# Matmuls of ones in TensorE's opening pauses, a new order of engines up to the first tile, and two attention bursts a tile instead of three

### What is the reference?

```python
for c in range(nc):                                   # chunks of 32 queries
    k_ctx = k[:, :, l_start:r_end]                    # 16 keys left, 8 right
    k_full = np.concatenate([mem_k, k_ctx], axis=2)   # 8 memory keys ahead
    scores = scale * np.matmul(q_c, k_full.transpose(0, 1, 3, 2))
    a = np.exp(scores - np.max(scores, axis=-1, keepdims=True))
    out[:, :, c_start:c_end] = np.matmul(a / (np.sum(a, -1, keepdims=True) + 1e-09), v_full)
...
gate = 1.0 / (1.0 + np.exp(-gate_pre))                # gate_pre: causal convolution of 5 taps on x
x = gate * (x @ w_val) @ w_out
...
xn = (x - mu) / np.sqrt(var + 1e-06) * g_ln
out = x + np.maximum(xn @ w_ch1, 0.0) @ w_ch2         # 512 -> 2048 -> 512
```

### Which lines change?

Matmuls of ones (`keep_busy`) are put at more places of TensorE's opening. The lists of loads, ScalarE, VectorE and GpSimd are reordered up to the first tile. Unit 2's probabilities are scaled on VectorE. The first tile's moments read PSUM, and its first up-projection takes the products in three passes (`up_first`). Each w2 block of the first tile is split a step earlier, and `W1_AT` puts the pieces of w1 at other steps. From the second tile on, two bursts of attention replace three; one unit of three uses the right halves of the scores banks, and `probs_t` has two buffers.

```diff
+
 def pv_at(t):
     b = SUB * (t + 1)
-    return {2: b + 1, 5: b + 2, 10: b + 3} if t == 0 else {0: b + 1, 3: b + 2, 10: b + 3}
+    return {2: [b + 1], 5: [b + 2], 10: [b + 3]} if t == 0 else {0: [b + 1, b + 2], 10: [b + 3]}
 
 
 def qk_at(t):
     b = SUB * (t + 1)
-    return {2: b + 2, 5: b + 3, 10: b + 4} if t == 0 else {0: b + 2, 3: b + 3, 10: b + 4}
+    return {2: [b + 2], 5: [b + 3], 10: [b + 4, b + 5]} if t == 0 else {0: [b + 3], 10: [b + 4, b + 5]}
 
 
 def inverses_at(t):
     b = SUB * (t + 1)
-    return {3: b + 2, 6: b + 3, 11: b + 4} if t == 0 else {1: b + 2, 4: b + 3, 11: b + 4}
+    return ({3: b + 2, 6: b + 3} if t == 0 else {1: b + 3}) | {11: b + 4, 12: b + 5}
 
 
 
 def transposes_at(t):
     b = SUB * (t + 1)
     both = (0, 1)
-    first = {0: (b + 1, both), 3: (b + 2, both)} if t == 0 else {1: (b + 2, both)}
-    return first | {8: (b + 3, (0,)), 9: (b + 3, (1,)), 13: (b + 4, (0,)), 14: (b + 4, (1,))}
+    first = {1: (b + 1, both), 3: (b + 2, both), 8: (b + 3, (0,)), 9: (b + 3, (1,))} if t == 0 else {2: (b + 3, both)}
+    return first | {12: (b + 4, (0,)), 13: (b + 4, (1,)), 14: (b + 5, both)}
 
 
 def conv_at(t):
...
 
-W1_AT = {0: 2, 1: 2, 2: 1, 3: 2, 4: 1, 9: 1, 10: 2, 11: 1}
+W1_AT = {1: 2, 2: 1, 3: 2, 4: 2, 6: 1, 8: 1, 9: 2, 10: 1}
 assert EARLY + sum(W1_AT.values()) == PIECES
...
         probs = [sb(f"probs_{r}", [P, H, WIN]) for r in range(2)]
-        probs_t = sb("probs_t", [PAIR, 2, H, 2 * CHUNK])
+        probs_t = [sb(f"probs_t_{r}", [PAIR, 2, H, 2 * CHUNK]) for r in range(2)]
         first_t = [sb(f"first_t_{r}", [P, DM]) for r in range(2)]
...
 
-        def scores_of(U):
-            return (z if U == 1 else accs if U == SUB else scores)[:, 0:2, :]
+
+        def scores_at(U, half, hh):
+            if U == SUB:
+                col = TILE + hh % 2 * WIN
+                return (scores if half else z)[:, hh // 2, col:col + WIN]
+            col = cols_of(U).start + hh * WIN
+            return (z if U == 1 else scores)[:, half, col:col + WIN]
+
+        def scores_parts(U):
+            if U == SUB:
+                return [(t[:, :, TILE:TILE + 2 * WIN].rearrange("p b (h k) -> p b h k", k=WIN),
+                         slice(a * HH, (a + 1) * HH)) for a, t in enumerate((z, scores))]
+            dst = z if U == 1 else scores
+            return [(dst[:, :, cols_of(U)].rearrange("p a (h k) -> p a h k", k=WIN), slice(0, H))]
 
         def first_t_bank(U):
-            return acc[U] if U < SUB else z[:, 0, :]
+            return acc[U] if U < SUB else scores[:, 0, :]
...
 
+
+        def right(U):
+            return U > 2 * SUB and U % SUB == 2
+
+        def cols_of(U):
+            return slice(HH * WIN, H * WIN) if right(U) else slice(0, HH * WIN)
+
+        def pv_bank(U, i):
+            if right(U):
+                return scores[:, i // 2, HH * WIN + i % 2 * P:HH * WIN + (i % 2 + 1) * P]
+            return m1[:, i * P:(i + 1) * P]
+
         def x_source(U):
...
             sp.dma_start(ident[:], ident_in).then_inc(ident_here, 16)
+            load_v(0)
             sp.wait_ge(qk_in[1], 32)
-            load_v(0)
             load_piece(0)
+            load_piece(1)
             sp.wait_ge(qk_in[2], 32)
             load_v(1)
-            load_piece(1)
+            load_piece(2)
             sp.wait_ge(v_in[0], 16)
-            load_piece(2)
+            load_v(2)
             load_piece(3)
             sp.dma_start(conv[:], conv_t).then_inc(conv_here, 16)
             sp.dma_start(g_ln[:], g_t).then_inc(gain_here, 16)
-            sp.wait_ge(raw_in[1], 16)
-            load_v(2)
+            sp.wait_ge(raw_in[stage_of(1)], 16)
             load_qk(3)
-            sp.wait_ge(raw_in[3], 16)
-            for n in range(KB, 2 * KB):
+            sp.wait_ge(v_in[1], 16)
+            load_piece(KB)
+            sp.wait_ge(v_in[2], 16)
+            for n in range(KB + 1, 2 * KB):
                 load_piece(n)
             for n in range(2 * KB, EARLY - 1):
                 load_piece(n)
             load_v(3)
             load_piece(EARLY - 1)
+            load_piece(EARLY)
+            load_w2_raw(0)
+            load_w2_raw(1)
             load_qk(4)
             load_v(4)
             load_w2_raw(2)
             load_w2_raw(3)
-            for n in range(EARLY, EARLY + SUB):
+            for n in range(EARLY + 1, EARLY + SUB):
                 load_piece(n)
-            load_w2_raw(0)
-            load_w2_raw(1)
...
-                        last = pe.matmul(m1[part:part + D, col:col + 2 * CHUNK], v_of(U)[:, cp, h, :],
-                                         probs_t[:, cp, h, :], start=True, stop=True)
+                        part, col = D * (h % 2), 2 * CHUNK * cp
+                        last = pe.matmul(pv_bank(U, h // 2)[part:part + D, col:col + 2 * CHUNK], v_of(U)[:, cp, h, :],
+                                         probs_t[U % 2][:, cp, h, :], start=True, stop=True)
                 last.then_inc(pv_done, 1)
...
 
-                    if s == 0:
+                    if s < 2:
                         pe.wait_ge(gate_done, KB)
-                    elif s == 1:
-                        pe.wait_ge(first_t_done, FIRST)
+                        pe.wait_ge(sub_done, FIRST)
                     else:
...
                                  k == 0, k == KB - 1)
+                last.then_inc(ch1_done, 1)
+
+            def up_first():
+
+                pe.wait_ge(xthi_done, SUB)
+
+                pe.wait_ge(xtlo_done, 1)
+                cols, dst = slice(0, P), z[:, 0, 0:TILE]
+                pe.wait_ge(w_hi_done, EARLY)
+                for k in range(KB):
+                    pe.matmul(dst, w1[0][:, k, cols], xt_hi[:, k, :], start=k == 0, stop=False)
+                pe.wait_ge(xtlo_done, SUB)
+                for k in range(KB):
+                    pe.matmul(dst, w1[0][:, k, cols], xt_lo[:, k, :], start=False, stop=False)
+                lo_wait(pe, EARLY - 1)
+                for k in range(KB):
+                    last = pe.matmul(dst, w1[1][:, k, cols], xt_hi[:, k, :], start=False, stop=k == KB - 1)
                 last.then_inc(ch1_done, 1)
...
@@ -606,16 +657,22 @@
             pe.wait_ge(ones_done, 1)
             keep_busy(7)
             qk(0)
+            keep_busy(3)
+            qk(1)
             keep_busy(4)
-            qk(1)
             qk(2)
+            keep_busy(4)
             transpose_first(0)
+            keep_busy(4)
             pv_first(0)
+            keep_busy(3)
             transpose_first(1)
+            keep_busy(2)
             transpose_first(2)
             pv_first(1)
             pv_first(2)
             qk(3)
+            keep_busy(3)
             val_first()
             for k in range(2):
                 for s in range(SUB):
@@ -623,20 +680,23 @@
             for s in range(SUB):
                 project_part(s, 2)
                 project_part(s, 3)
-                if s == 1:
-                    transpose_first(3)
+            transpose_xn(0, 0)
+            transpose_first(3)
+            transpose_xn(0, 1)
+            transpose_xn(0, 2)
             pv_first(3)
-            for s in range(SUB):
-                transpose_xn(0, s)
             qk(4)
             for t in range(NT):
                 n = t + 1
                 for s in range(NB):
-                    up(t, s)
-                    if s in pv_at(t):
-                        pv(pv_at(t)[s])
-                    if s in qk_at(t):
-                        qk(qk_at(t)[s])
+                    if t == 0 and s == 0:
+                        up_first()
+                    else:
+                        up(t, s)
+                    for U in pv_at(t).get(s, []):
+                        pv(U)
+                    for U in qk_at(t).get(s, []):
+                        qk(U)
                     if n < NT:
                         if s in val_at(t):
                             val(n, val_at(t)[s])
...
                         lo_wait(act, PIECES - 1)
-                if n == 0 and s == SUB - 1:
-
-                    act.wait_ge(xn_done, SUB)
+                if n == 0:
+
+                    act.wait_ge(xn_done, s + 1)
                 act.activation(y[n % 2][:, s, :], y_bank(n, s), ACT.Copy).then_inc(yout_done, 1)
...
@@ -744,21 +806,20 @@
             exps(2)
             split_hi(0)
             split_hi(1)
+            first_t_to_sbuf(1)
             split_hi(2)
-            first_t_to_sbuf(1)
+            first_t_to_sbuf(2)
             round_x(0)
-            first_t_to_sbuf(2)
             split_hi(3)
-            split_hi(4)
-            split_hi(5)
             round_x(1)
             round_x(2)
             first_tap(0, 0)
             first_tap(0, 1)
-            exps(3)
-            split_hi(6)
+            split_hi(4)
+            split_hi(5)
             gate_sigmoid(0, 0)
             first_tap(0, 2)
+            split_hi(6)
             split_hi(7)
             gate_sigmoid(0, 1)
             round_h(0, 0)
@@ -770,14 +831,17 @@
```

(147 more changed lines are left out.)

### Where does the old version spend its time?

How to read it: one execution, slowest core, us unless ns; L and a number is a source line. 1 busy time by engine, 2 the same in 40 slices (tenths; PEclk the granted TensorE clock), 3 DMA queues, 4 the chain that set the end, 5 groups by cost and what they waited for, 6 DMA issues and landing times.

```text
span 758.4 us, 14114 instructions
## 1 busy us (share of the span) xinstructions
PE 742.5 (98%) x5915; PEld 664.2 (88%) x5915; DVE 385.5 (51%) x780; ACT 220.7 (29%) x396; POOL 155.8 (21%) x147
## 2 busy tenths in 40 slices
PE   6979999999999999999999999999999999999998
PEld 4868998989889898888988899888998989989997
DVE  5865853666346654467435664355743655123112
ACT  3766452322212322123221231213221222112110
POOL 3758454211211112011120111101111111100000
PEclk8799999999999999999999999999999999999999
DMA  7846943564244622455242642435423432225341
GB/s 248 286 132 219 337 145 121 179 225 139 85 139 145 212 99 75 151 182 166 84 136 89 207 167 84 135 107 191 141 86 101 154 112 84 83 94 169 112 138 70
DMA packets 37870, 110.56 MB, mean 146 GB/s; under 512 B 4528, under 2 KB 4656, under 8 KB 37808
## 3 DMA queue, kind: packets, MB, share of 16 engines
q1 hardware_dynamic: 37808, 109.67, 43.9%
HBM read 94.97 MB, written 14.68 MB: 145 GB/s over the span
## 4 chain that ended last, share of the span: by engine, by line
PE 93%; DMA 3%; POOL 1%; issue 1%; DVE 1%; ACT 1%; SPq 0%; POOLq 0%; DVEq 0%; ACTq 0%
PE acc L421 12%; PE acc L423 12%; PE acc L422 12%; PE z L421 12%; PE z L423 11%; PE z L422 11%; PE m L421 5%; PE m L423 5%; PE m L422 5%; PE m L486 3%; PE scores L438 2%; PE scores L563 1%; DMA v<-in_v_first 1%; DMA k<-in_k_t 1%; DMA stage<-in_w_val 1%
## 5 line engine op out<-in xcount | busy, mean ns | idle before, releaser
L938 DVE SCALAR_TENSOR_TENSOR hid_lo<-z,hid_hi 128x384 fp32r<-128x384 f32 x128 | 71.3, 557 | 277.2 <-ACT hid_hi L739 277.0
L421 PE MATMUL z<-xt_hi,w_hi 128*128 128x384 f32 x512 | 173.5, 339 | 1.4 <-POOL w_lo L1020 0.7
L423 PE MATMUL z<-xt_hi,w_lo 128*128 128x384 f32 x512 | 172.3, 337 | 0.0
L422 PE MATMUL z<-xt_lo,w_hi 128*128 128x384 f32 x512 | 172.1, 336 | 0.0
L739 ACT ACTIVATE hid_hi<-z 128x384 fp32r<-128x384 f32 x128 | 62.8, 491 | 347.3 <-PE z L423 347.3
L421 PE MATMUL acc<-w,hid_hi 128*128 128x512 f32 x384 | 153.7, 400 | 2.3 <-issue 2.3
L423 PE MATMUL acc<-w,hid_lo 128*128 128x512 f32 x384 | 151.6, 395 | 0.0
L422 PE MATMUL acc<-w,hid_hi 128*128 128x512 f32 x384 | 151.3, 394 | 0.0
L421 PEld LDWEIGHTS z<-xt_hi,w_hi 128*128 128x128 f32 x512 | 96.2, 188 | 8.0 <-POOL w_lo L1020 1.2
L422 PEld LDWEIGHTS z<-xt_lo,w_hi 128*128 128x128 f32 x512 | 96.2, 188 | 5.3
L423 PEld LDWEIGHTS z<-xt_hi,w_lo 128*128 128x128 f32 x512 | 96.2, 188 | 0.0
(11 more groups left out here) (138 smaller groups left out, 850.6 us busy)
## 6 DMA issues: line engine op xcount, KB each, us to landing
w<-w_kept SPq DMA_DIRECT2D x112, 512.0 KB, 3.3
k<-in_k_t SPq DMA_DIRECT2D x23, 384.0 KB, 5.5
w_kept<-w SPq DMA_DIRECT2D x16, 512.0 KB, 5.0
v<-in_v_w SPq DMA_DIRECT2D x20, 384.0 KB, 5.0
out_y<-y SPq DMA_DIRECT2D x24, 256.0 KB, 4.5
q<-in_q_t SPq DMA_DIRECT2D x23, 256.0 KB, 5.0
stage<-in_w SPq DMA_DIRECT2D x18, 256.0 KB, 4.6
y<-in_w SPq DMA_DIRECT2D x14, 256.0 KB, 4.1
```

The costliest lines, as they stand in the source:

```text
L421: pe.matmul(dst, sh, mh, start=first, stop=False)
L422: pe.matmul(dst, sh, ml, start=False, stop=False)
L423: return pe.matmul(dst, sl, mh, start=False, stop=last)
L938: dve.scalar_tensor_tensor(hid_lo[j % 2][:], z[:, j % 2, 0:TILE], 0.0, hid_hi[j % 2][:].bitcast(F32), ALU.max, ALU.subtract).then_inc(hidl ...
```

### How fast was the old version?

| what | value |
|---|---|
| median of three runs | 760.71 us (760.45 to 760.81) |
| profiled execution | 760.15 us, span 758.4 us |
| TensorE matmul busy | 742.5 us (98%) |
| VectorE, ScalarE, GpSimd busy | 385.5, 220.7, 155.8 us |
| TensorE busy in 10 to 20 us, 20 to 30 us | 5.70, 8.64 us |
| granted clock in 10 to 20 us, 20 to 30 us | 0.69, 0.63 |
| granted clock from 30 us on | 1.00 |
| step from one 128x384 matmul's start to the next, and of 128x512, at full clock | 0.174, 0.233 us |
| moved by DMA in 0 to 10, 10 to 20, 20 to 30 us | 243, 271, 364 GB/s |

### Did it help?

Run time stayed within half a per cent, up by 0.50%.

The changed kernel took 765.44 us (median of 7 runs) where the kernel before took 760.81 us beside it: 1.0050 of it, 95% interval 1.0035 to 1.0066. It is slower, by a few tenths of a per cent. The span of the profiled execution grew from 758.4 to 763.6 us.

The account below looks back on a forecast made before the run. TensorE was taken to bound the kernel from about 62 us on, with time to win only in the opening and at burst edges: 760.7 - 5.5 + 1.8 - 1.4 = 755.6 us; predicted 755.5 us, between 751.5 and 759.5 us.

Parts of the forecast that it names:

- the opening: Up to the first down-projection: earlier dense matmuls, fuller clock, moments from PSUM and a vanished pause gain 5.5 us.
- one burst of attention fewer a tile: Later tiles: burst edges cost about 0.1 us ahead and 0.11 us behind; one fewer in six or seven tiles gives 1.4 us.
- pauses of the first tile: First tile: a new pause of about 2.5 us at step 4, an old 0.7 us gone; 1.8 us lost.
- the pause of 2.34 us: Before the first down-projection: the pause goes, because its weight is split one step earlier.
- The clock term: Opening: twelve dense matmuls near 0.3 us each, at granted clock 0.63, would be about 1.4 us shorter at full clock.
- Reading the moments from PSUM: Opening: moments read PSUM directly, so the first up-projection moves from 49.51 to about 46 us, convolution eating part.
- A new pause of about 2.5 us at step 4: First tile: piece 15 of w1 is split only after step 3, where only 2.1 us of matmuls cover it.
- The 0.7 us at another step: First tile, step 11: the 0.7 us that a late split cost there, despite 4.9 us of covering matmuls, would go.
- The way to a slower end that I named: Opening returns only 1 us, step 4's pause reaches 3.5 us, VectorE's scores hold a block 0.3 us a tile; slower 0.06.

### Why was the prediction wrong?

The prediction was 755.5 us, 5 us faster: 5.5 us from the opening and 1.4 us from one burst of attention fewer a tile, less 1.8 us for pauses of the first tile. The kernel came out 1.3 to 4.6 us slower (ratios 1.0022 and 1.0050 in two measurements). The step that failed is the opening: it gave 1.2 us and not 5.5 us, above all because the dense matmuls of the value projection started 1.9 us later and not 2 us earlier (the first point below). What made the kernel slower than before are two losses.

**The main cause is a piece of w1 that the new order splits too late.** TensorE needs piece 15 at step 4 of the first tile, and the new order splits it behind step 3, on GpSimd behind a block of w2 and a unit's probabilities. TensorE stands for 3.00 us, to the hundredth in all five profiled executions with that order, and in the first of them the clock then ran at half over the next fifteen matmuls, 1.66 us more. With that one piece split one step earlier, and nothing else changed, the kernel took 0.9989 (0.9969 to 1.0008) of the kernel before, and in the profiled executions the first tile shrank from 93.7 to 90.1 us. The pause itself was forecast, at 2.5 us; nothing won elsewhere made up for it.

**A second loss of about the same size goes with the new matmuls of ones.** With the ones of the kernel before, and piece 15 still late, the changed kernel took 0.9995 (0.9975 to 1.0015). With both edits it took 0.9942 (0.9919 to 0.9965): 756.74 us beside 762.42 us. So the two losses add, and without them the rest of the change is a gain of 0.6%.

How the ones cost is shown in part. TensorE stops inside bursts of small matmuls where no semaphore is waited for: behind the 53rd of the fourth unit's 64 scores (for 0.68 to 2.23 us), and behind the 125th of 128 in one long burst (1.15 to 1.69 us). In thirteen such gaps the matmuls went on 1.2 to 1.5 us after a packet of TensorE's instruction queue had landed. With 21 matmuls more at the very start the gap in these scores moved exactly 21 matmuls earlier; with 16 fewer it left them, and the convolution began 1.8 us earlier. Counted over TensorE's whole list, the gap has 476 matmuls ahead of it with and without the 21 more; the gaps ahead of it have 349 (changed kernel), 223 (21 more) and 222 (16 fewer), steps of about 126 matmuls and as many weight loads. That is a supply of instructions that runs dry at fixed places of the list, not a wait for data. 47 packets for about 11,870 loads and matmuls are about 250 each. The Trainium skill's "Runtime: NRT & Kernel Launch", Instruction fetch mechanics, says that instructions are refilled in 16 KiB blocks of 256. The trace agrees (0.77 MB in 47 packets). The Trainium skill calls the cost of crossing a block mostly hidden; here it is not, in bursts that spend 128 instructions (64 loads, 64 matmuls) in 0.8 us.

The gaps are not the whole of the second loss; the other part goes with the place of the half clock. With the old ones and piece 15 early it lay at 13.8 to 27.5 us, for the most part ahead of the dense matmuls, which began at 23.0 us; in the second profile of the changed kernel it lay at 44.2 to 54.5 us, and the stretch from the first transposition of the normalized rows to the first down-projection took 14.4 us there and 10.1 us with both edits. With piece 15 early and the new ones, the one execution of ten with the granted clock whole took 757.71 us, the five in which it averaged 0.992 or 0.993 took 761.36 to 762.78 us. That the new ones bring the half clock to the later place is not shown: one profiled execution with the old ones had it at 45.3 to 55.6 us as well. How the loss divides stays open.

Point by point:

- *The opening, 5.5 us gained by the first down-projection: this step failed.* (Its parts, 3.5 us up to the first up-projection and the pause of 2.34 us, come to 5.8 us.) That point moved from 56.28 to 55.05 us, 1.2 us, and in the second profile to 56.51 us. The forecast had the dense matmuls start 2 us earlier, because x is rounded earlier. The rounding did end earlier, at 21.7 us and not 24.4 us. But ahead of the dense matmuls TensorE's list holds the fourth unit's scores, with the gap of 2.23 us in them, and now three matmuls of ones, 1.44 us; both were put at nothing, and the dense matmuls started 1.9 us later, at 26.31 us. The clock term came in part: the ones held the clock from 10 to 20 us (1.00, 0.69 before), but it was at half from 20.9 to 27.7 us, and the twelve dense matmuls took 2.8 us, 3.5 us before and 2.1 us in the second profile, where the clock was whole. Reading the moments from PSUM did not shorten the tail: from the last matmul of the output projection to the first up-projection it took 7.5 us, 6.6 us before, with waits of 1.23 and 0.64 us ahead of the transpositions. Nor would an earlier start alone have given the rest, for the convolution on VectorE sets the pace next: in the new order its first tap waits for the fourth unit's scores, and those held it until 25.82 us, 25.00 us before. With both edits and no gap in the scores it started at 23.93 us, and the first up-projection at 48.95 us, not at 46 us; and where the dense matmuls began at 22.93 us with the clock whole, TensorE waited 0.57 us for the low part of the gated product that the convolution feeds.
- *The pause before the first down-projection, 2.34 us, would go:* it did.
- *A new pause of about 2.5 us at step 4:* right in place and cause, 3.00 us in size. The half clock behind it, 1.66 us, was not in the sum.
- *The 0.7 us at another step would go:* it did, but three new waits of 0.74, 0.94 and 0.31 us came in the first tile, for probs x values and for gated x.
- *One burst fewer, 1.4 us gained:* the term was too small and its risk was missed. A tile went from 91.08 to 90.55 us, and the six from the first to the last transposition went from 543.6 to 539.7 us, 3.8 us less, in the kernel with both edits, where no gap came. A second unit's scores or values behind a first cost less than the first: 32 probs x values took 1.08 us and 64 took 2.01 us, 64 scores 0.79 us and 128 scores 1.44 us. But the gap in one long burst and the clock behind it took 1.4 to 3.5 us back, and with three bursts the kernel measured the same, 1.0044 (1.0023 to 1.0065).
- *The way to a slower end that I named, 763 us:* near in time, in part by luck. The pause was 3.0 us, and 1.2 us of the opening came back; but loads did not pace it, and VectorE's scores held no block.

### What carries over to other kernels?

When a piece of work is moved later in an in-order list, count what stands ahead of it on the engine that ends it, and the cover that the consumer has in that step: here three operations of 1.0 to 1.3 us on GpSimd, the first of them behind ScalarE, against 2.1 us of matmuls. Filler matmuls are not free even in a pause: they are instructions, and shift every later matmul against the ends of the instruction packets; look for pauses inside a burst that no semaphore explains, and see whether adding a few instructions at the start moves them. A clock held at full gains no more than the next engine's slack: with the new ones and the clock whole the first transposition of the normalized rows began at 42.15 us, with the old ones and the first dense matmuls at half clock at 43.10 us, and of the gain TensorE lost 0.57 us in a wait for VectorE's convolution.

### What did the runs show of the hardware?

- TensorE's instructions come in packets of 16 KB that take 0.9 to 2.1 us, and in thirteen gaps the engine went on 1.2 to 1.5 us after the landing; a long burst of small matmuls stood for 0.3 to 2.3 us at a packet's end.
- The same pause of 3.00 us was followed by half clock in three of five profiled executions (in the first of the changed kernel 0.83 of full from 70 to 80 us) and not in the other two (1.00); there the half clock came earlier, behind the waits near 42 us (in the second of the changed kernel 0.71 from 40 to 50 us, 0.78 from 50 to 60 us).
- At the kernel's very start, ahead of the first record of the granted clock, 28 matmuls of 128 columns on ones took 6.23 us and 7 of 512 columns 3.35 us: a quarter of the columns cost about half the time, not a quarter. Those of 512 columns began 0.43 us apart, where 0.233 us is the step at full clock.
